# Attention with routing: logits and x transposes in different half tiles, router steps and GpSimd's pieces at other places

**Profile.** The page is one execution under the profiler, slowest core; times in us unless marked ns, Lnnn a source line. Parts: engine busy times, 40 slices in busy tenths (PEclk is TensorE's granted clock), DMA queues, the critical chain, the costliest instruction groups (busy, mean ns, idle before and its releaser), DMA issues.

```text
span 686.3 us, 10906 instructions
## 1 busy us (share of the span) xinstructions
PE 632.8 (92%) x3421; PEld 523.3 (76%) x3422; DVE 274.3 (40%) x609; ACT 258.6 (38%) x511; POOL 109.4 (16%) x230
## 2 busy tenths in 40 slices
PE   8788878666799999999989999999999999999995
PEld 7666656556588888888868888888888888888884
DVE  6566767663545554644652541113111113121110
ACT  2665656420644645646654521113211113111112
POOL 3014544463100000000030220000400001000002
PEclk9998998877899999999999999999999999999999
DMA  8973629105746657657494210000300000000001
GB/s 262 299 242 115 176 100 276 59 17 185 276 153 198 230 184 252 207 179 271 162 337 168 92 48 0 1 1 0 122 0 0 0 0 31 31 0 0 0 0 61
DMA packets 36027, 81.22 MB, mean 118 GB/s; under 512 B 2656, under 2 KB 14048, under 8 KB 35616
## 3 DMA queue, kind: packets, MB, share of 16 engines
q0 software_dynamic: 13296, 55.35, 23.2%
q1 hardware_dynamic: 22128, 24.49, 12.0%
q10 hardware_dynamic: 576, 1.05, 0.5%
HBM read 65.37 MB, written 15.51 MB: 118 GB/s over the span
## 4 chain that ended last, share of the span: by engine, by line
PE 80%; DMA 7%; issue 5%; ACT 3%; POOL 2%; DVE 2%; DVEq 0%; POOLq 0%; SPq 0%; ACTq 0%
PE wide L658 13%; PE wide L660 13%; PE wide L659 13%; PE bank L658 9%; PE bank L660 9%; PE bank L659 8%; PE bank L565 3%; PE bank L577 3%; DMA slot_x<-x_sorted 3%; PE wide L595 3%; DMA k_sb<-k_in 2%; PE wide L549 2%; PE wide L612 2%; PE wide L686 1%; DMA raw<-wab_in 1%
## 5 line engine op out<-in xcount | busy, mean ns | idle before, releaser
L659 PE MATMUL wide<-ffn_xT,wbuf 128*128 128x512 f32 x288 | 112.0, 389 | 0.0
L660 PE MATMUL wide<-ffn_xT,wbuf 128*128 128x512 f32 x288 | 112.0, 389 | 0.0
L658 PE MATMUL wide<-ffn_xT,wbuf 128*128 128x512 f32 x288 | 112.0, 389 | 0.0
L1200 DVE TENSOR_TENSOR prod<-wide,a_sb 128x512 f32<-128x512 f32 (+1 forms) x39 | 25.1, 649 | 194.9 <-ACT a_sb L896 194.9
L896 ACT ACTIVATE a_sb<-wide 128x512 f32<-128x512 f32 (+1 forms) x39 | 21.7, 564 | 195.3 <-PE wide L660 195.3
L1154 DVE TENSOR_TENSOR wbuf<-raw,wbuf 128x2048 f32 (+1 forms) x36 | 80.9, 2288 | 35.6 <-ACT wbuf L824 35.6
L824 ACT ACTIVATE wbuf<-raw 128x2048 f32 (+1 forms) x36 | 66.9, 1907 | 16.4 <-issue 8.7
L660 PEld LDWEIGHTS wide<-ffn_xT,wbuf 128*128 128x128 f32 x288 | 54.1, 188 | 11.3
L659 PEld LDWEIGHTS wide<-ffn_xT,wbuf 128*128 128x128 f32 x288 | 54.1, 188 | 11.3
L658 PEld LDWEIGHTS wide<-ffn_xT,wbuf 128*128 128x128 f32 x288 | 54.1, 188 | 11.1
L658 PE MATMUL wide<-wbuf,slot_xT 128*128 (+1 forms) x128 | 52.3, 408 | 5.1 <-DVE slot_xT L1161 3.0
(11 more groups left out here) (166 smaller groups left out, 1063.9 us busy)
## 6 DMA issues: line engine op xcount, KB each, us to landing
raw<-w_in POOLq DMA_DIRECT2D x16, 2048.0 KB, 9.9
raw<-wab_in POOLq DMA_DIRECT2D x3, 2048.0 KB, 9.3
k_sb<-k_in SPq DMA_DIRECT2D x12, 448.0 KB, 4.9
slot_x<-x_sorted SPq DMA_DIRECT2D x17, 257.0 KB, 2.7
y_sorted<-slot_y SPq DMA_DIRECT2D x16, 257.0 KB, 6.2
q_sb<-q_in SPq DMA_DIRECT2D x12, 256.0 KB, 3.3
v_own<-v_in SPq DMA_DIRECT2D x12, 256.0 KB, 4.3
v_win<-v_in SPq DMA_DIRECT2D x12, 192.0 KB, 3.8
```

Of the source, the lines that this page charges most:

```text
L658: nc.tensor.matmul(out, left[0], right[0], start=first, stop=False)
L659: nc.tensor.matmul(out, left[0], right[1], start=False, stop=False)
L660: return nc.tensor.matmul(out, left[1], right[0], start=False, stop=last)
L1200: V.tensor_tensor(prod[:, f % 2, at_], ab_ps[f % 2][1][:, at_], a_sb[:, at_], ALU.mult).then_inc(s_g, 1)
```

**Starting point.**

- measured time, median of 3 (lowest, highest): 691.75 us (690.13, 694.89)
- the profiled execution's own time: 688.05 us
- its span: 686.3 us
- TensorE busy over the span: 632.8 us (92%)
- TensorE busy, 30:60, 60:90, 90:120, 120:150 us: 25.69, 22.87, 26.60, 20.63 us
- granted clock there (1.00 is 2.4 GHz): 0.87, 0.96, 0.83, 0.83
- TensorE's work for one tile at the full clock, by pieces of the chain: scores 2 x 1.06, transposes 2 x 1.04, values 2 x 1.02, o transposes 0.63, logits 0.81, ranks about 0.2: 7.9 us
- VectorE in a tile without a piece of GpSimd beside it (102.2 to 109.3 us, no gap): 7.1 us
- last product with v ends / last scatter is issued / first slot's rows are there: 146.7 / 162.88 / 171.6 us

**Task.**

```python
# attention: B=2, H=8, S=768, D=64; n_global=8, n_local=96
keep = is_global | is_local                  # 8 global keys, the last 96
scores = q @ k.T / sqrt(D) - slopes[h] * dist
a = softmax(where(keep, scores, -1e9))
x = (a @ v) as (B * S, H * D)                # 1536 rows of 512
# experts: E=8, 512 -> 1024 -> 512
logits = x @ w_gate                          # 1536 x 8
e_idx = argmax(logits, axis=1)               # the first one at a tie
gate_w = softmax(logits)[e_idx]
eom = 1 / (1 + exp(-(x @ w_output_gate)))
x = gate_w * eom[e_idx] * (relu(x @ w1[e_idx]) @ w2[e_idx])
# gated layer, F2 = 1536
out = ((x @ w_a) * (x @ w_b)) @ w_out
```

**Patch.**

- TensorE: `logits` (even steps) holds the router product alone, and stands before `values`. The transposes of o are a function of their own, `transpose_o`, in the odd step behind it, together with `ranks`; `values` comes last in a step.
- VectorE: the choice is made in the even step of the logits (lag 4 instead of 5), `make_x` and `copy_rank` in the odd step (lag 5 instead of 6 and 7), `invert_weight` at lag 6 instead of 8, behind the choice. ScalarE's `router_exps` go from lag 7 to 5.
- The choice: the maxima are ranked straight from the logits, and the count is made from `cand` in one operation that doesn't wait for `chosen`: 4 waits instead of 5.
- GpSimd: `first_low` stands before `place`, and the second four pieces begin one tile earlier (5 instead of 6). `place` waits for the scatter of two tiles before.

```diff
-        LAG_RDEN, LAG_OUT, LAG_CHOICE, LAG_X, LAG_RANK, LAG_FACTS, LAG_WEIGHT = 3, 4, 5, 6, 6, 7, 8
+        LAG_RDEN, LAG_OUT, LAG_X, LAG_WEIGHT = 3, 4, 5, 6
+        ALL_STEPS = STEPS + LAG_X - 1
-        LOW_AFTER = [1, 6]
+        LOW_AFTER = [1, 5]
...
                 pool.wait_ge(s_rexp, tt + 1)
+                pool.wait_ge(s_scat[par], 16 * (tt // 2) + 16)
...
-                place(t, t % 2)
                 for m in range(2):
                     if 0 <= t - LOW_AFTER[m] < LOW_PARTS:
                         first_low(m, t - LOW_AFTER[m])
+                place(t, t % 2)
...
                 pe.wait_ge(s_oc1, t + 1)
                 if t:
-                    pe.wait_ge(s_x, t)
-                if t >= 2:
-                    pe.wait_ge(s_rankc, t - 1)
-                for k in range(KD):
-                    nc.tensor.transpose(x_ps[:, k * P:(k + 1) * P], oT[:, k, :], ident[:])
+                    pe.wait_ge(s_lgc, 2 * t - 1)
+                    pe.wait_ge(s_rankc, t)
                 for c in range(PAIRS):
...
+            def transpose_o(t):
+                if t:
+                    pe.wait_ge(s_x, t)
+                for k in range(KD):
+                    last = nc.tensor.transpose(x_ps[:, k * P:(k + 1) * P], oT[:, k, :], ident[:])
+                last.then_inc(s_xt, 1)
...
-                if 0 <= u - LAG_PV < STEPS:
-                    values(u - LAG_PV)
                 t = tile_at(u, LAG_OUT)
                 if t is not None:
                     logits(t)
-                t = tile_at(u, LAG_RANK)
+                t = tile_at(u, LAG_X)
                 if t is not None:
+                    transpose_o(t)
                     ranks(t)
+                if 0 <= u - LAG_PV < STEPS:
+                    values(u - LAG_PV)
...
                 if t:
-                    act.wait_ge(s_lg, t)
+                    act.wait_ge(s_xt, t)
                 nc.scalar.activation(oT[:].rearrange("p k n -> p (k n)"), o_ps[t % 2], ACT.Copy).then_inc(s_oc1, 1)
...
-            def subtract_maximum(tt, par):
-                V.tensor_scalar(pre[:, par, 1, :], logit[:, par, 0:E], top[:, 0:1], None, ALU.subtract).then_inc(s_pick, 1)
-            def rank_zeros(tt, par):
-                V.scalar_tensor_tensor(cand[:], pre[:, par, 1, :], 0.0, c_rank[:], ALU.is_equal, ALU.mult).then_inc(s_pick, 1)
+            def rank_maxima(tt, par):
+                dve.wait_ge(s_pick, 4 * tt + 1)
+                V.scalar_tensor_tensor(cand[:], logit[:, par, 0:E], top[:, 0:1], c_rank[:], ALU.is_equal,
+                                       ALU.mult).then_inc(s_pick, 1)
+                V.tensor_scalar(pre[:, par, 1, :], logit[:, par, 0:E], top[:, 0:1], None, ALU.subtract)
...
-            def count_chosen(tt, par):
-                dve.wait_ge(s_pick, 5 * tt + 5)
-                V.tensor_tensor(chosen_sum[:, 1 - par, :], chosen_sum[:, par, :], chosen[:, par, :],
-                                ALU.add).then_inc(s_choice, 1)
+                V.scalar_tensor_tensor(chosen_sum[:, 1 - par, :], cand[:], top[:, 1:2], chosen_sum[:, par, :],
+                                       ALU.is_equal, ALU.add).then_inc(s_choice, 1)
...
-            for u in range(STEPS + LAG_FACTS - 1):
-                t = tile_at(u, LAG_FACTS)
-                if t is not None:
-                    copy_rank(t)
-                t = tile_at(u, LAG_WEIGHT)
-                if t is not None:
-                    invert_weight(t)
+            for u in range(ALL_STEPS):
                 if u < STEPS:
                     for i in range(QUAD):
                         add_bias(u, i)
                 if 0 <= u - LAG_T < STEPS:
                     copy_probT(u - LAG_T)
-                t = tile_at(u, LAG_CHOICE)
+                t = tile_at(u, LAG_OUT)
                 if t is not None:
-                    for first_step, second_step in choice:
-                        first_step(t, t % 2)
-                        second_step(t, t % 2)
+                    for step in choice:
+                        step(t, t % 2)
+                t = tile_at(u, LAG_WEIGHT)
+                if t is not None:
+                    invert_weight(t)
                 t = tile_at(u, LAG_X)
-                if t is not None:
+                if t is not None and t < T - 1:
+                    make_x(t)
+                    copy_rank(t)
+                elif t == T - 1:
+                    copy_rank(t)
                     make_x(t)
```

More of the change, by code:

```diff
@@ L124, in build @@
         logit = at("logit", [P, 2, 2 * E], F32, misc + 7 * KB)
-        top = at("top", [P, 8], F32, misc + 7 * KB + 128)
+        top = at("top", [P, 2], F32, misc + 7 * KB + 128)
         pre = at("pre", [P, 2, 2, E], F32, misc + 7 * KB + 192)
@@ L200, in build @@
         s_lg = sem("logits_made")
+        s_xt = sem("x_transposed")
         s_lgc = sem("logits_copied")
@@ L619, in ranks @@
                 nc.tensor.matmul(rank_ps, ones_b[:], chosen_sum[:, t % 2, :], start=False, stop=True).then_inc(s_rank, 1)
-            for u in range(STEPS + LAG_RANK - 1):
+            for u in range(ALL_STEPS):
                 if u < STEPS:
@@ L990, in find_maximum @@
                 V.tensor_scalar(pre[:, par, 0, :], logit[:, par, E:2 * E], -1.0, None, ALU.mult)
-            def subtract_maximum(tt, par):
-                dve.wait_ge(s_pick, 5 * tt + 1)
-                V.tensor_scalar(pre[:, par, 1, :], logit[:, par, 0:E], top[:, 0:1], None, ALU.subtract).then_inc(s_pick, 1)
-            def rank_zeros(tt, par):
-                dve.wait_ge(s_pick, 5 * tt + 2)
-                V.scalar_tensor_tensor(cand[:], pre[:, par, 1, :], 0.0, c_rank[:], ALU.is_equal, ALU.mult).then_inc(s_pick, 1)
+            def rank_maxima(tt, par):
[3 more added lines that the diff above has]
+                V.tensor_scalar(pre[:, par, 1, :], logit[:, par, 0:E], top[:, 0:1], None, ALU.subtract)
             def find_first(tt, par):
-                dve.wait_ge(s_pick, 5 * tt + 3)
+                dve.wait_ge(s_pick, 4 * tt + 2)
                 V.tensor_reduce(out=top[:, 1:2], in_=cand[:], axis=AX.X, op=ALU.max).then_inc(s_pick, 1)
             def mark_chosen(tt, par):
-                dve.wait_ge(s_pick, 5 * tt + 4)
+                dve.wait_ge(s_pick, 4 * tt + 3)
                 V.tensor_scalar(chosen[:, par, :], cand[:], top[:, 1:2], None, ALU.is_equal).then_inc(s_pick, 1)
-            def count_chosen(tt, par):
-                dve.wait_ge(s_pick, 5 * tt + 5)
-                V.tensor_tensor(chosen_sum[:, 1 - par, :], chosen_sum[:, par, :], chosen[:, par, :],
-                                ALU.add).then_inc(s_choice, 1)
-            choice = [(unscale, add_heads), (find_maximum, subtract_maximum), (rank_zeros, find_first),
-                      (mark_chosen, count_chosen)]
+                V.scalar_tensor_tensor(chosen_sum[:, 1 - par, :], cand[:], top[:, 1:2], chosen_sum[:, par, :],
+                                       ALU.is_equal, ALU.add).then_inc(s_choice, 1)
+            choice = [unscale, add_heads, find_maximum, rank_maxima, find_first, mark_chosen]
             def add_bias(u, i):
@@ L1057, in make_x @@
                 dve.wait_ge(s_den, 2 * t + 2)
-                dve.wait_ge(s_lg, t + 1)
+                dve.wait_ge(s_xt, t + 1)
                 dve.wait_ge(s_scat[par], 16 * (t // 2) + 16)
```

**Outcome.** The edit saved 3.7% of the run time.

The changed kernel takes 664.01 us (median of 4, 659.81 to 665.37) against 690.94 us for the kernel before (median of 4, 684.22 to 694.89): ratio 0.9631, 95% interval 0.9543 to 0.972. The profiled execution has a span of 658.1 us against 686.3.

What follows compares the result with a forecast made beforehand. The prediction took TensorE to bound the attention stretch only through its own waits. Ten tiles' 23 us and the tail's 4 sum to 27, less 4 for collisions and clock drops, giving 669 us, between 659 and 681.

Steps and rivals of the forecast that it cites:

- The wait for the scaling goes, ten tiles give 23 us: Attention: the o transposes stop waiting for VectorE's x scaling, now made two steps before; ten tiles give 10 x 2.35 = 23 us.
- The period will be 8.6 us: TensorE's 7.9, and 0.7 for the exponentials; VectorE needs 7, less than TensorE: Attention, per tile: 7.9 us of matmuls plus 0.7 of waits on exponentials, instead of 10.95; VectorE needs about 7.
- The count on mixed types, and the pieces behind a send, keep the pieces away from the choice: VectorE's count, 2.40 us beside GpSimd's 2.34 us pieces, else 0.16, changes instruction; the pieces run away from the choice.
- 4 us off for new collisions and clock drops: Taken off the summed gain of 27 us, for pieces colliding with VectorE's small scalar operations and clock drops that stay.
- The tail gives some 4 us: From TensorE's last value product to the last scatter, 16 us: one piece less (2.3) and shorter lags give some 4.
- Half-clock time shrinks with the idle time: Attention, 90 to 150 us, granted clock 0.83: part of the 23 us is half-clock time, expected to shrink with idle time.
- The rival: Attention: the choice waits for its own step's logits, delaying biases; period 11.5 us, kernel 698 us; chance 0.04 for slower by over 1%.

**Why the prediction was right, and where it was right by luck.**

The forecast was 669 us (659 to 681) with faster as the likely case, and 664.01 us were measured.

**The main cause of the gain is that VectorE and TensorE no longer wait for each other in every tile.** Before, TensorE's transposes of a tile's attention output (the o transposes) waited for VectorE's scaling of the tile before, made in the same half tile, and VectorE's rank copy and biases then waited for what TensorE had behind those transposes. Tiles took 10.93 us (router product from 35.37 to 144.68, ten tiles), though at the full clock neither engine had more than 8 us of work for one. After the change they take 8.57 us (34.79 to 120.47). Of the 23.6 us that ten tiles gained, 12.5 are TensorE's idle time (20.7 to 8.2) and 11.1 its busy time for the same work (88.59 to 77.47), as the granted clock rose from 0.88 to 1.00.

Moving the scaling alone one half tile earlier, in the kernel before, took it from 692.31 to 677.30 us, a ratio of 0.9796 against 0.9631 for the whole change: this much, about half, is shown directly. The rest is found by leaving out. With everything changed but TensorE's order put back, the kernel took 665.29 against 693.70 us (0.9579), with GpSimd's order put back 660.57 against 692.31 (0.9526), and the count's new form alone in the kernel before gave nothing (1.0019). So the gain sits in the order of the router's steps on VectorE and their followers: scaling earlier, choice in the other half tile, shorter lags. The last two were not run by themselves. Logits and x transposes in different half tiles on TensorE gave nothing that can be measured while VectorE set the pace; alone in the kernel before they were not run.

**"The wait for the scaling goes, ten tiles give 23 us": right.** The idle time in front of the o transposes, 21.1 us, is gone. (The forecast had it at up to 3.97 us at once; the longest was 4.4.) Ten tiles give 10 x (10.93 - 8.57) = 23.6 us by the traces.

**"The period will be 8.6 us: TensorE's 7.9, and 0.7 for the exponentials; VectorE needs 7, less than TensorE": right number, wrong engine.** The steady period was 8.73 us (router product at 67.78, 76.52 and 85.24), and VectorE set it: it was busy 29.5 of 30 us, and TensorE waited for its maxima. GpSimd's instruction of 2.4 us on 128x1024 elements, a piece of the splitting of the weights, holds up one small operation of VectorE in each tile that has one, the addition of 1e-9 to the row sums: it takes 2.13 us instead of 0.16. Without these 2.0 us of waiting the period is 6.8 us, near the 7 that were forecast for VectorE's list; with the addition left out VectorE was busy 25.93 of 30 us at 7.60 us a tile, which is 6.6. TensorE's work was 7.6 us rather than 7.9, and the exponentials cost nothing: with the addition left out TensorE was busy 30.00 of 30 us. The two errors, VectorE's 7 without the stall of 2 and TensorE's 8.6 where 7.6 was enough, met at nearly the same number: that is luck.

**"The count on mixed types, and the pieces behind a send, keep the pieces away from the choice": the first half wrong, the second half true and worth nothing.** VectorE's count of the chosen experts in its new form, put alone into the kernel before, was still held up (2.41 us) and changed nothing (1.0019, 0.9979 to 1.0059). The pieces did leave the choice, and met the addition to the row sums instead, in every one of the eight tiles with a piece, where the old order had met the count in two. With GpSimd's old order put into the changed kernel, they met operations of the choice (2.07 us), and the kernel took 660.57 us, no longer than with the new order.

**"4 us off for new collisions and clock drops": mis-sized, and taken off at the wrong place.** Without the held-up addition the kernel took 651.74 us, ratio 0.94 against 0.9574 with the addition in another form that was held up just as long: 1.74% of 693 us, or 12 us, is what the collision costs the changed kernel. (The run also leaves out the 0.16 us of the addition itself, for which VectorE has room at 7.60 us a tile.) It was not to be taken off beside a period of 8.6 us, since that period has it inside already. Without the deduction the forecast would have been 665.

The traces agree with what the Trainium skill says on this, SBUF — State Buffer, section "SBUF: two separate sides": VectorE and GpSimd share a pair of ports as an exclusive lock, held for a whole instruction, which a VectorE operation needs in a two-port mode or with two SBUF inputs (then against a GpSimd instruction that reads SBUF). The addition ended 0.04 us after the piece (68.88 and 68.84). The form with two SBUF inputs waited as long (2.12 us, median), whatever its types, and the reciprocal and the reduction (0.19 and 0.16 us) ran inside a piece. Which of the two instructions came first can't be read from the rows: the count's starts at 83.11, 0.04 us before the piece's, and it was the count that waited. By the Trainium skill's rule the count's new form had to be held up, as it has two SBUF inputs; I had looked at its types.

**"The tail gives some 4 us": right, by one way of cutting it.** From the router product of the eleventh tile to the last scatter it was 18.2 us before (144.68 to 162.88) and is 14.1 (120.47 to 134.57), and the first tile's product comes 0.6 us sooner: 23.6 + 4.1 + 0.6 = 28.3, the whole difference between the two traces. Counted as it was forecast, from the end of the last product with v to the last scatter, the tail went from 16.2 to 9.8 us, which is 6.3; in the changed kernel that product comes later behind the router product. Moving the scaling alone left the tail as it was: from the last scores to the last scatter 27.0 us before, 27.5 with that edit, 19.4 with the whole change. GpSimd's new order, with no piece started on that way, is 3.5 of it (22.9 us with the old order in the changed kernel), though the last scores came 3.5 us later for it; the shorter lags are left with about 4.

**The clock.** "Half-clock time shrinks with the idle time" held: granted 1.00 from 60 to 120 us, where it was 0.96 and 0.83. The 11.1 us that TensorE's busy time fell by fit this: a mean of 0.88 over ten tiles is some 26 us at the lower level, where the same eight score instructions took 2.08 us and not 1.13. No run here holds the clock and changes the waits, so whether the waits alone brought the clock down isn't shown; in the run with the scaling moved alone it was in between (0.95 over ten tiles, against 0.88 and 1.00). The turn-taking cost more at the lower level, 1.99 and 2.02 us for VectorE's two waits against 1.62 and 1.07 at the full clock.

**The rival** was that the choice, in the same half tile as its logits, would hold back the next biases and bring 11.5 us a tile. It didn't: from 60 to 110 us VectorE has no wait at all for the logits. Even with the products with v put before the logits again it had none there.

**What to carry to other kernels.**

Where two engines each have room and neither is busy, look for a pair of waits that point at each other within one period, and move the producer a whole step earlier; here the producer was on VectorE, and moving TensorE's side alone wasn't tried. Before calling an engine the bound, add to its list the time that its operations are held up by others, and ask again after each move which operation now stands beside the long instruction of GpSimd. Moving a collision doesn't remove it, so first see which operations run freely beside it: here the reciprocal and the reduction, not tensor_scalar, tensor_tensor or scalar_tensor_tensor on SBUF operands.

**What the runs showed of the hardware.**

- A VectorE operation of 0.16 us on 128x8 elements takes up to 3.00 us beside a piece of GpSimd of 2.4 us (84.19, after the change); in that case it began 0.56 us before the piece did, next to GpSimd's DMA issue at 83.91 (0.85 us). The traces with the addition in another form (2.99 us) and with TensorE's order put back (3.00 us) show it in the same tile, again next to a DMA issue of 0.85 us. I had not expected that a DMA issue of GpSimd could hold VectorE as well; that it is the issue that holds it wasn't tested.
- A 128x1024 piece of GpSimd didn't slow VectorE's biases (0.42 us beside one and without), whose one tensor input lies in PSUM and the other in SBUF.
